# Attention, MLP and expert layer on one core: row turns with positions of their own, exponential and reciprocal moved

## The chip, the cores and the metric

The kernel runs on one core of a Trainium2 chip. The metric is the time of one execution on the device in microseconds (us); the median of three runs of the kernel before is 1187.47 us.

## What is computed

Three layers follow one another, all in fp32 (4 batches, 8 heads, 576 positions, head size 64, so 2304 tokens of width 512):

```python
scores = q @ k.T / sqrt(64)                      # attention, per batch and head, 576 x 576
kth = np.partition(scores, -32)[..., -32]        # keep the 32 largest of each row
p = softmax(np.where(scores >= kth, scores, -1e9))
x = heads_to_rows(p @ v)                         # 2304 x 512

h = x @ w_in                                     # MLP, 512 -> 2048 -> 512
g = np.where(h > 0, h, exp(min(h, 0)) - 1)       # ELU
x2 = g @ w_out

logits = normed(x2) @ normed(expert_emb).T / tau # 8 experts, one for each token
e = argmax(logits); gate = softmax(logits)[e]
out = gate * (relu(x2 @ w1[e]) @ w2[e])
```

## The kernel before

All engines run programs of their own, written out by hand, and meet at semaphores. Each engine executes its instructions in the order of its program.

**Slots.** Attention is cut into 144 tiles of 128 queries by 576 keys (36 for each batch: 16 of block 0, the first 256 query rows, and 20 of block 1, the other 320). The main loop has one slot `s` for each tile, and 8 more. A tile passes through the slots as a pipeline. TensorE makes scores two tiles ahead (`score`, L649 and L639; half 0 at the head of the slot, half 1 after the turn) and `prep` (L622) turns queries and keys of the next unit. ScalarE copies scores out of PSUM (`score_evac`, L949). VectorE finds the 32nd largest of a row with MAX8 and MATCH_REPLACE8 (L1218, L1227), and GpSimd prepares the halves for that. The rest is the softmax of an older tile: `drop` (ScalarE, L956), `mask` (GpSimd, L535), `expo` (ScalarE, L970, with the row's sum), `total` and `reciprocal` (VectorE, L1250, L1255), `divide` (GpSimd, L487). One slot later TensorE turns the probabilities (`turn`, L658, L659), ScalarE copies them (`turned`, L979), and TensorE multiplies them with the values (`weigh`, L678).

**ScalarE's order in a slot** is: scores half 0, `prep`, `expo`, `bias`, `x_high`, `drop`; then the MLP's first position; then `turned` and scores half 1; then the MLP's second position. `mask` of a tile is GpSimd's work in the slot before that tile's `expo`.

**MLP positions.** The MLP of a batch lies between the attention tiles of the next one. `mlp_schedule` lists 72 positions, two for each slot of a batch (position 2m at pos 0, before the turn; 2m+1 at pos 1, after it). For each of the two token blocks there are 16 hidden chunks (`hidden`, 12 matmuls, L701, in PSUM bank i % 2), then 4 output chunks (`down`, L710) cut into parts, so that a position holds one part. Hidden chunk `i` needs its bank free: ScalarE takes Relu and Exp of it (L1014, L1016) and VectorE the last step of the ELU (L1325). In the first batch the positions of block 0 start in slot 21 at a slower pace, and from slot 25 on a batch takes 36 slots. The last batch's positions from 38 on run after the main loop, without attention, with the routing of the expert layer placed by the slots in which its down products end (`DOWN_AT`, `EARLY`).

**Row turns.** The MLP's result lies transposed in `x2_t`. A `rows` operation turns one tile of it back: TensorE makes four transposes into PSUM bank 0 (L720) and the logits (eight columns, L727, into `prep_ps`, which `prep` uses too). ScalarE copies the rows into a free part of `g` (L1026), squares them in place for their norm (L1027, which frees bank 0 through `mlp_free`), copies the logits (L1030, which frees `prep_ps` through `logits_out`) and issues the store (L1032). Block 0's two turns stand in one position with hidden chunks 1 and 3 of block 1, block 1's three with hidden chunks 1, 3 and 5 of the next batch's block 0. The next hidden chunk after a turn is an even one and needs bank 0.

**The end.** Once all hidden chunks are done, expert weights are loaded and split by ScalarE and VectorE under the last down products, the routing of the finished tiles is worked out, and a loop over experts makes the output.

## Time and profile before

| | |
|---|---|
| median of three runs | 1187.47 us (1187.01 to 1190.32) |
| the profiled execution | 1188.81 us, of which the span in the profile is 1187.1 us |
| TensorE (PE) busy | 1112.9 us, 94% |
| VectorE (DVE) busy | 917.1 us, 77% |
| ScalarE (ACT) busy | 731.9 us, 62% |
| GpSimd (POOL) busy | 602.5 us, 51% |
| mean granted clock of TensorE | 0.973 of full speed |

The span begins with the first instruction and ends with the last. Busy time is the time in which an engine executes instructions of the program; the rest it waits. The ends of matmuls are modelled, so TensorE may be shown busy for a little longer than the next matmul's start. The attention and the MLP take the span up to about 850 us, the expert layer the rest; the attention starts alone, and the MLP joins it at about 120 us.

### The profile page before, as it was taken

The page shows a single profiled execution, that of the slowest core. Times are in us where ns is not written, and L with a number is a line of the kernel's source. Part 1 is how long each engine was busy: PE and PEld are TensorE (multiplying, and loading weights), DVE is VectorE, ACT ScalarE, POOL GpSimd, SP SyncE. Part 2 cuts the span into 40 slices and gives each one's busy share as a digit, 9 for nine tenths or more (in the row PEclk, how much of TensorE's full clock was granted, in tenths as well). Part 3 has the DMA queues.
Part 4 walks back from the last instruction along what each step waited for, and adds up shares of the span by engine and source line. Part 5 has one row for each costly group of instructions (what it writes and reads, how often), then busy time and mean ns, then how long its engine had stood idle before and what let it go on. Part 6 is the DMA issues. An engine that isn't in the chain of part 4 may idle for free.

```text
span 1187.1 us, 24896 instructions
## 1 busy us (share of the span) xinstructions
PE 1112.9 (94%) x7703; PEld 875.7 (74%) x7703; DVE 917.1 (77%) x3453; ACT 731.9 (62%) x1817; POOL 602.5 (51%) x704
## 2 busy tenths in 40 slices
PE   5566989999999999999999999999999999999997
PEld 2334777787678778768878876878977788888886
DVE  6899999879999979999987999993168555536341
ACT  5567885677678568768856866873453444535331
POOL 5687887657766656776665577663000121111211
PEclk9877899999999999999999999999999999999999
DMA  7302011110001120000111000000071365326301
GB/s 242 87 6 59 14 26 26 41 34 7 7 23 33 25 53 22 7 7 29 40 26 45 16 7 7 29 2 1 18 283 32 113 230 211 119 97 222 144 29 41
DMA packets 84009, 73.06 MB, mean 62 GB/s; under 512 B 60518, under 2 KB 64614, under 8 KB 83888
## 3 DMA queue, kind: packets, MB, share of 16 engines
q1 hardware_dynamic: 77712, 56.11, 15.3%
q0 software_dynamic: 3520, 10.75, 2.7%
q10 hardware_dynamic: 2656, 4.74, 1.1%
q8 instruction: 57, 0.93, 0.4%
q14 instruction: 64, 0.52, 0.1%
HBM read 62.14 MB, written 10.22 MB: 61 GB/s over the span
## 4 chain that ended last, share of the span: by engine, by line
PE 82%; ACT 4%; DVE 3%; issue 3%; POOL 2%; ACTq 0%; DVEq 0%; POOLq 0%
PE mlp L710 22%; PE mlp L701 17%; PE pv_ps L678 7%; PE sc L649 6%; PE tp L658 4%; PE tp L846 4%; PE tp L847 3%; PE sc L819 3%; PE tp L850 3%; PE sc L820 3%; PE sc L828 3%; PE mlp L803 2%; PE prep_ps L622 2%; PE tp L659 1%; DVE top L1218 1%
## 5 line engine op out<-in xcount | busy, mean ns | idle before, releaser
L535 POOL TENSOR_TENSOR probs<-scores,probs 128x576 f32<-128x576 f32 x144 | 204.0, 1417 | 221.3 <-ACT probs L956 211.8
L710 PE MATMUL mlp<-g,wout 128*128 128x320 f32 (+1 forms) x1024 | 276.9, 412 | 1.6 <-issue 1.6
L1218 DVE MAX8 top<-larger_of 128x8 f32<-128x288 f32 x576 | 247.0, 450 | 2.2
L710 PEld LDWEIGHTS mlp<-g,wout 128*128 128x128 f32 x1024 | 185.1, 190 | 63.2 <-issue 22.4
L1227 DVE MATCH_REPLACE8 larger_of<-top,larger_of 128x288 f32<-128x288 f32 x432 | 189.3, 444 | 0.0
L949 ACT COPY scores<-sc 128x288 f32<-128x288 f32 x288 | 103.6, 405 | 114.0 <-PE sc L649 98.5
L701 PE MATMUL mlp<-x_h,win_h 128*128 128x256 f32 (+1 forms) x512 | 164.1, 320 | 6.3 <-ACT mlp L1027 5.0
L701 PE MATMUL mlp<-x_h,win_l 128*128 128x256 f32 (+1 forms) x512 | 152.3, 297 | 0.0
L701 PE MATMUL mlp<-x_l,win_h 128*128 128x256 f32 (+1 forms) x512 | 152.1, 297 | 0.0
L1218 DVE MAX8 top<-smaller_of 128x8 f32<-128x288 f32 x288 | 129.1, 448 | 0.0
L502 POOL TENSOR_TENSOR smaller_of<-smaller_of,larger_of 128x288 int32<-128x288 int32 x144 | 115.0, 799 | 12.8 <-DVE larger_of L1214 1.7
L495 POOL TENSOR_TENSOR smaller_of<-scores 128x288 int32<-128x288 int32 x144 | 115.1, 799 | 12.2 <-ACT scores L949 11.6
L701 PEld LDWEIGHTS mlp<-x_h,win_h 128*128 128x128 f32 x512 | 97.9, 191 | 30.4 <-issue 20.0
L649 PE MATMUL sc<-k_t,q_t 64*64 64x288 f32 x1024 | 107.6, 467 | 11.5 <-DVE larger_of L1214 8.8
L979 ACT COPY probs_t<-tp 128x640 f32<-128x640 f32 x144 | 98.8, 686 | 30.2 <-PE tp L659 29.2
L487 POOL TENSOR_SCALAR probs<-probs,rowrec 128x576 f32<-128x576 f32 x144 | 107.6, 747 | 14.5 <-DVE rowrec L1255 14.2
L970 ACT ACTIVATE probs<-probs,negmax 128x576 f32<-128x576 f32 x144 | 112.8, 783 | 3.1 <-POOL probs L535 1.3
L678 PE MATMUL pv_ps<-probs_t,vals 128*64 128x128 f32 (+3 forms) x1600 | 106.1, 283 | 7.4 <-ACT probs_t L979 4.5
L956 ACT ACTIVATE probs<-scores,thr 128x576 f32<-128x576 f32 x144 | 111.9, 777 | 0.0
L658 PE MATMUL tp<-ident,probs 128*128 128x128 f32 x576 | 91.6, 284 | 21.2 <-POOL probs L487 21.2
L678 PEld LDWEIGHTS pv_ps<-probs_t,vals 128*64 128x64 f32 (+1 forms) x1600 | 87.2, 146 | 31.2 <-issue 22.3
L578 POOL DMA_INDIRECT out_rows<-y_now,scatter_ids x21 | 21.4, 1020 | 163.1 <-DVE y_now L1472 150.5
(226 smaller groups left out, 2139.7 us busy)
## 6 DMA issues: line engine op xcount, KB each, us to landing
w_exp<-in_moe_w SPq DMA_DIRECT2D x16, 2048.0 KB, 13.3
raw_q<-in_q SPq DMA_DIRECT2D x64, 64.0 KB, 2.2
raw_k<-in_k SPq DMA_DIRECT2D x32, 128.0 KB, 2.3
vals<-in_v SPq DMA_DIRECT2D x32, 128.0 KB, 2.4
g<-in_moe_w_in SPq DMA_DIRECT2D x8, 512.0 KB, 4.8
wout<-in_moe_w_out SPq DMA_DIRECT2D x1, 4096.0 KB, 17.6
x_rows<-g ACTq DMA_DIRECT2D x12, 256.0 KB, 2.0
x_rows<-g ACTq DMA_DIRECT2D x8, 192.0 KB, 2.1
```

Of the source, the lines that this page charges most:

```text
L495: pool.tensor_tensor(smaller_of[:, T % 2, :].bitcast(I32), s_[:, 0:HS], s_[:, HS:S], ALU.add).then_inc(summed_up, 1)
L502: pool.tensor_tensor(m_, m_, larger_of[:, T % 4, :].bitcast(I32), ALU.subtract).then_inc(folded, 1)
L535: pool.tensor_tensor(pr, scores[:, T % NSC, :], pr, ALU.subtract).then_inc(mask_done, 1)
L649: mm = pe.matmul(sc[n % 2][at:at + D, 0:HS], q_t[of, u % 2, g_ * P + at:g_ * P + at + D], k_t[of, j, keys], start=True, stop=True)
L658: pe.transpose(tp[:, c * P:(c + 1) * P], probs[:, T % 3, c * P:(c + 1) * P], ident[:, :])
L678: mm = pe.matmul(pv_ps[of, 0:n], vals[rows_, j, c, of], probs_t[rows_, buf, at:at + n], start=(c == 0), stop=(c == NCH - 1))
L701: mm = pe.matmul(mlp_ps[bank_][:, 0:NB[blk]], wp[:, c, i * P:(i + 1) * P], xp[blk][:, c * NB[blk]:(c + 1) * NB[blk]], start=(k_ == 1), sto ...
L710: mm = pe.matmul(mlp_ps[bank_][:, 0:NB[blk]], wout[:, c, i * P:(i + 1) * P], g[:, c * NB[blk]:(c + 1) * NB[blk]], start=(c == 0), stop=(c ...
L956: act.activation(probs[:, T % 3, 0:S], scores[:, T % NSC, :], ACT.Relu, bias=thr[:, T % 2, 1:2], scale=-BIG).then_inc(dropped, 1)
L970: act.activation(probs[:, T % 3, 0:S], probs[:, T % 3, 0:S], ACT.Exp, bias=negmax[:, T % 3:T % 3 + 1], scale=SCALE, accum_out=rowsum[:, T ...
L1218: ins = dve.max(ranks(T, half, 8 * r, 8 * r + 8), folds(T, half))
L1227: chain.mark(dve.match_replace(out=w_, in_to_replace=ranks(T, half, 8 * r, 8 * r + 8), in_values=w_, imm_value=NEG), ("without", T, half, r))
```

## The change

Six edits, all of order; no operation is added or dropped.

1. Block 0's row turns (in block 1's hidden phase) become positions of their own, behind hidden chunks 3 and 9 in place of 1 and 3: positions 36 (pos 0 of m = 18) and 43 (pos 1 of m = 21).
2. To keep 72 positions, block 1's four down products have 6, 5, 6 and 5 parts in place of 6 each; block 0's stay at 4 each.
3. Block 1's row turns stay in a hidden chunk's position, now that of chunks 3, 7 and 11 in place of 1, 3 and 5.
4. ScalarE copies a turn's logits before it squares the rows, not after.
5. ScalarE's `expo` goes to the head of its slot, before scores half 0 and `prep`.
6. On VectorE `total` and `reciprocal` move behind the tile's last MAX8, `reciprocal` behind `scaled`.

```diff
@@ -289,16 +289,19 @@
         def mlp_schedule():
 
 
-            BEHIND = ((1, 3), (1, 3, 5))
-            PARTS = (4, 6)
+            BEHIND = ((3, 9), (3, 7, 11))
+            PARTS = ((4, 4, 4, 4), (6, 5, 6, 5))
             positions = []
             for blk in range(2):
                 for i in range(FC):
 
                     extra = [("rows", 1 - blk, BEHIND[1 - blk].index(i), 0, 1)] if i in BEHIND[1 - blk] else []
-                    positions.append([("hidden", blk, i, 0, 1)] + extra)
+                    if blk:
+                        positions += [[("hidden", blk, i, 0, 1)]] + [[op] for op in extra]
+                    else:
+                        positions.append([("hidden", blk, i, 0, 1)] + extra)
                 for d in range(KD):
-                    positions += [[("down", blk, d, part, PARTS[blk])] for part in range(PARTS[blk])]
+                    positions += [[("down", blk, d, part, PARTS[blk][d])] for part in range(PARTS[blk][d])]
 
 
             used, by_act, chunk, numbered = [0, 0], [0, 0], [0, 0], []
@@ -1024,10 +1027,10 @@
                         tok = S * (mb - blk) + blk * NB[0] + off
                         wait(act, mlp_done[0], N)
                         act.copy(row(i, rows_), mlp_ps[0][0:rows_, :]).then_inc(row_ready, 1)
+                        wait(act, logits_done, tile + 1)
+                        act.copy(raw_logits[0:rows_, tile, :], prep_ps[0:rows_, 0:E]).then_inc(logits_out, 1)
                         act.activation(mlp_ps[0][0:rows_, :], mlp_ps[0][0:rows_, :], ACT.Square,
                                        accum_out=sumsq[0:rows_, tile:tile + 1]).then_inc(mlp_free[0], 1)
-                        wait(act, logits_done, tile + 1)
-                        act.copy(raw_logits[0:rows_, tile, :], prep_ps[0:rows_, 0:E]).then_inc(logits_out, 1)
                         wait(act, row_ready, tile + 1)
                         act.dma_start(x2_dram[tok:tok + rows_, :], row(i, rows_)).then_inc(x2_out, 16)
 
@@ -1054,14 +1057,14 @@
                 u, t = place(s, TPU)
                 nxt = unit(u + 1)[1] if u + 1 < NU else None
                 G = scored_in(s)
+                if 0 <= s - 3 < NT:
+                    expo(s - 3)
                 if G is not None:
                     score_evac(G, 0)
                 if nxt == 0 and t in (0, 1):
                     prep(u + 1, t)
                 if nxt == 1 and t in (1, 3):
                     prep(u + 1, t // 2)
-                if 0 <= s - 3 < NT:
-                    expo(s - 3)
                 if 0 <= s - 1 < NT:
                     bias(s - 1)
                 if 0 <= s - 5 < NT and ends_group(s - 5):
@@ -1300,17 +1303,17 @@
                     meet(old)
                 if new is not None:
                     without(new, 1, 0)
+                if old is not None:
+                    threshold(old)
+                if new is not None:
+                    chain.until(("without", new, 1, 0))
+                    eight(new, 1, 1)
                 if summed is not None:
                     total(summed)
                 if old is not None:
-                    threshold(old)
+                    scaled(old)
                 if summed is not None:
                     reciprocal(summed)
-                if new is not None:
-                    chain.until(("without", new, 1, 0))
-                    eight(new, 1, 1)
-                if old is not None:
-                    scaled(old)
                 if weighed is not None:
                     x_low(weighed)
                 for step in mlp_steps(s, 0):
```

## Rows read from the trace of the kernel before

**Rows 1.** The page, part 1: busy us, share of the span, instructions.

```profile
PE 1112.9 (94%) x7703; PEld 875.7 (74%) x7703; DVE 917.1 (77%) x3453; ACT 731.9 (62%) x1817; POOL 602.5 (51%) x704
```

**Rows 2.** Busy time by stretch: lead-in; batch 1's block 1, hidden, then down products.

```profile
core 0: us, PE busy (x) PEld busy (x) DVE busy (x) ACT busy (x) POOL busy (x), PEclk, DMA share, GB/s
47.47:99.24 51.77, 32.67 (x242) 21.11 (x241) 48.66 (x206) 33.23 (x88) 43.87 (x47) 0.70 0.11 31
430.11:480.40 50.29, 48.40 (x411) 42.25 (x409) 43.71 (x174) 39.27 (x103) 29.76 (x32) 1.00 0.11 30
480.40:540.92 60.52, 60.52 (x413) 41.17 (x412) 58.97 (x253) 40.06 (x106) 44.28 (x48) 1.00 0.04 8
```

**Rows 3.** Waits of TensorE after 226 us: releaser, us in total, times, longest.

```profile
PE mlp L701 <- ACT mlp L1027: 5.0, 8, 0.9
PE prep_ps L622 <- ACT raw_logits L1030: 2.7, 3, 1.0
```

**Rows 4.** Waits of VectorE from 40 to 120 us.

```profile
DVE rowsum L1250 <- ACT probs L970: 3.4, 7, 0.8
```

**Rows 5.** Timeline, 66.4 to 73.0 us: start, us, engine, line [idle before <-releaser].

```profile
67.84 0.70 ACT L949 COPY scores<-sc 128x288 f32<-128x288 f32 x2 [3.55 <-PE sc L649]
...
68.43 0.79 ACT L970 ACTIVATE probs<-probs,negmax 128x576 f32<-128x576 f32 x1
...
69.34 0.15 DVE L1250 TENSOR_SCALAR rowsum<-rowsum 128x1 f32<-128x1 f32 x1 [0.50 <-ACT probs L970]
...
69.44 0.79 ACT L956 ACTIVATE probs<-scores,thr 128x576 f32<-128x576 f32 x1
...
70.31 1.41 POOL L535 TENSOR_TENSOR probs<-scores,probs 128x576 f32<-128x576 f32 x1 [1.64 <-ACT probs L956]
...
71.69 0.75 POOL L487 TENSOR_SCALAR probs<-probs,rowrec 128x576 f32<-128x576 f32 x1
...
72.50 0.90 PE L658 MATMUL tp<-ident,probs 128*128 128x128 f32 x3 [3.20 <-POOL probs L487]
```

**Rows 6.** Timeline, 36 to 40.5 us.

```profile
36.47 0.69 PE L622 MATMUL prep_ps<-ident,raw_q 128*128 128x128 f32 x2 [5.86 <-DMA raw_k<-in_k]
...
38.36 0.15 DVE L1250 TENSOR_SCALAR rowsum<-rowsum 128x1 f32<-128x1 f32 x1 [3.12 <-ACT probs L970]
```

**Rows 7.** Waits of VectorE from 120 to 226 us.

```profile
DVE rowsum L1250 <- ACT probs L970: 2.0, 3, 0.8
```

**Rows 8.** Timeline, 446.5 to 451.7 us: batch 1's second row turn.

```profile
446.84 0.60 PE L720 MATMUL mlp<-ident,x_t 128*128 128x128 f32 x4
...
447.28 0.96 PE L727 MATMUL prep_ps<-emb_t,x_t 128*128 128x8 f32 x8
...
447.89 0.57 ACT L1026 COPY g<-mlp 128x512 f32<-128x512 f32 x1
...
448.35 0.59 ACT L1027 ACTIVATE mlp<-mlp 128x512 f32<-128x512 f32 x1
...
449.00 0.79 ACT L970 ACTIVATE probs<-probs,negmax 128x576 f32<-128x576 f32 x1
449.11 0.41 PE L701 MATMUL mlp<-x_h,win_h 128*128 128x320 f32 x1 [0.87 <-ACT mlp L1027]
...
449.86 0.77 ACT L956 ACTIVATE probs<-scores,thr 128x576 f32<-128x576 f32 x1
...
450.97 0.60 PE L658 MATMUL tp<-ident,probs 128*128 128x128 f32 x4
```

**Rows 9.** Timeline of TensorE, 359 us: hidden 6 after block 1's third turn.

```profile
359.26 0.39 PE L701 MATMUL mlp<-x_h,win_h 128*128 128x256 f32 x1 [0.23 <-ACT mlp L1027]
```

**Rows 10.** The page, part 6: a row tile's store, KB, median us to landing.

```profile
x_rows<-g ACTq DMA_DIRECT2D x12, 256.0 KB, 2.0
```

**Rows 11.** Timeline of VectorE, 905 to 907 us: the last logits.

```profile
906.41 0.17 DVE L1524 COPY raw_logits<-prep_ps 128x8 f32<-128x8 f32 x1 [1.33 <-PE prep_ps L779]
```

**Rows 12.** TensorE by stretch around batch 2's first turn: us, busy, granted clock, DMA.

```profile
640.00:650.00 10.00, 8.98 (x73) 0.83 0.39 99
```

## The prediction

> **What bounds the kernel now.** I read the page's busy times first. TensorE is busy 94% of the span, VectorE 77% [rows 1]. That is an average over two regimes, so next I took busy times by stretch [rows 2]. In the lead-in (slots 6 to 16, before any MLP work) VectorE is busy 48.7 of 51.8 us and TensorE 32.7: VectorE is the bound there. In a later batch TensorE is busy 48.4 of 50.3 us while block 1's hidden products run and 60.52 of 60.52 while its down products run. There VectorE is idle 6.6 and 1.6 us, and that costs nothing. So a faster order on VectorE or ScalarE can pay only in the lead-in and in the first batch up to about 226 us; later only TensorE's own idle time can be won or lost. The waits list says what that idle time is: after 226 us its largest items are both behind the row turns, 5.0 us on the Square (L1027) and 2.7 us on the logits' copy (L1030) [rows 3].
>
> **Exponential first, reciprocal last.** In the lead-in VectorE's only regular wait is `total` (L1250) on the exponential: 3.4 us in 7 waits, one for each pair of slots [rows 4]. One pair shows why [rows 5]. ScalarE stands idle for 3.55 us until TensorE's scores arrive at 67.84, copies them (0.70), and only then starts the exponential, at 68.43; `total` waits 0.50 for it. The exponential's own input was ready before: its mask is a step of the slot before on GpSimd, and ScalarE was idle. Put first, it runs in that idle time. On VectorE, `total` moves behind one MAX8, so even an exponential that is some 0.4 us late no longer stops the engine. All seven waits should go: -3.4 us.
>
> Is another chain then the limit? The loop of the same rows is scores copied, exponential, drop (69.44), mask (70.31, after a GpSimd wait on the drop), divide (71.69), TensorE's turn (72.50, after 3.20 us of waiting), product with the values, next scores. Two slots take 10.35 us by it (51.77 us for ten slots, [rows 2]). Without the exponential's 0.88 us (68.43 to 69.31) it is 9.5 us, and VectorE's own work is 48.66 / 5 = 9.7 us. So VectorE becomes the limit, and the gain is its waits, not the 0.88. The reciprocal, placed later by a MAX8 (0.44) and the small steps, is due when the mask ends; in these rows the mask ends at 71.72, 2.2 us after `total` ended, so the move is covered. Where the mask is early, the divide waits up to 0.5 us more; TensorE's turn is a step later, and I cost it at nothing, 0.5 us at worst.
>
> The first such wait is 3.12 us [rows 6], but behind it stands an input transfer: TensorE waits 5.86 us for raw keys until 36.47, ScalarE's `prep` and `bias` stand behind that, and VectorE's next slot waits for the bias. Bounds: 0 and 3.1. I take 0.6, the distance by which drop and mask can move up. Between 120 and 226 us `total` waits 2.0 us in three places [rows 7], most of them where TensorE is already dense; bounds 0 and 2.0, I take 0.6. Part sum: -3.4 - 0.6 - 0.6 = -4.6 us (bounds -1.5 and -6.5). After 226 us the new order moves ScalarE's work earlier under products that run anyway: 0.
>
> **Block 0's row turns, own positions 36 and 43.** Before, they stand behind hidden 1 and 3 in the same odd position. There ScalarE gets to the row copy straight after the hidden chunk's two steps: hidden 3 ends where the transposes start, 446.84, and the row copy starts 1.05 us later, 447.89. From the copy's start to TensorE's next product (449.11) it is 1.22 us; transposes and logits occupy TensorE for 1.4, so it waits 0.87 [rows 8]. The first of the two waits about 0.9 too, on the logits' copy (2.7 us in three batches, [rows 3]). Per batch 1.8, in three batches 5.3.
>
> After, the first turn follows hidden 3 as position 36. That is an even one, so for ScalarE it is behind the head of the next slot: exponential, bias and drop, 449.00 to 450.63 or 1.63 us [rows 8]. Row copy at 1.05 + 1.6 = 2.6 us after hidden 3; then 1.22, and 0.1 for the logits' copy that now stands before the Square: bank 0 is free at about 3.9. TensorE has transposes and logits (1.4) and one turn of probabilities, about 0.5 (0.60 with its modelled end, [rows 8]), and is then at hidden 4, which needs bank 0: it waits 2.0 us. The second turn (position 43, odd) has the next slot's hidden 10 right behind it, with no score or `prep` in between; ScalarE has two copies of about 0.7 each before the row copy, TensorE a turn and a score. Nearest row 0.87, at most 1.3 with both copies late; I take 1.1. Per batch 3.1, in three batches 9.3: +4.0 us (bounds +1 and +5).
>
> **Block 1's turns** stay in their odd positions but go from hidden 1, 3, 5 to 3, 7, 11. The one behind hidden 5 made TensorE wait 0.23 us [rows 9], in three batches 0.7. Behind 3 and 7 a product with the values follows (1.3 us), behind 11 a score and a `prep`. All cover it: -0.7 (bounds 0 and -1.1). The rows' stores, issued on ScalarE's own queue, move along; they have to land before a later hidden chunk overwrites the rows, block 1's three positions on and block 0's two. A position is 2.8 us (110.8 us for 40, [rows 2]) and a store lands in about 2 us [rows 10], so both are covered, block 0's by some 2 us once copy and wait are taken off.
>
> **The last batch.** Its two turns of block 0 have no attention around them; each waits for the Square as before (what [rows 3] leaves of 5.0 after three of 0.87 and three of 0.23 is 1.7, two of 0.85), and 0.1 longer with the logits' copy ahead: +0.2. The down products in 6, 5, 6, 5 parts are the same matmuls; the routing steps placed by their ends come 2 to 3 chunks (1.1 to 1.7 us) later. What hides that is VectorE's 1.33 us of slack before the last logits [rows 11]; if it is gone, up to 0.5 us.
>
> **The clock.** In two of three batches the granted clock falls to its lower level at the first row turn (mean 0.83 over 10 us, so 1.7 us of full-speed time lost each, [rows 12]), after transposes, eight-column logits and an idle wait. The profiled execution holds both. The new waits stand at similar places with fewer small products around them; between none and all six could fall. I take one: -1.7.
>
> A page of the notes speaks against this part. The Trainium skill, "TensorE: Matmul & The Clock Gate", section "A second HAM failure mode: psum-queue depth-cycling", says that idling briefly but often between groups of products is enough to lose the clock again and again. By that rule every new wait would cost a dip; by the trace two of the three first turns did and none of the second ones, with nearly the same wait, did.
>
> **Sum.** Profiled execution 1188.8 us (span 1187.1, 1.7 around it; 1.3 above the median, about one dip of the clock). 1188.8 - 4.6 + 4.0 - 0.7 + 0.2 - 1.7 = 1186.0 us.
>
> **Rivals.**
> (a) The first turn's wait is not 2.0 us but as before, because ScalarE has done exponential, bias and drop ahead of hidden 3's steps. For it: ScalarE often idles. Against: its queue is in order, and hidden 3's Relu stands before them. 1186.0 - 3.0 = 1183.0.
> (b) No dip of the clock at the row turns: 1186.0 - 1.7 = 1184.3.
> (c) The change does not do what it says: the exponential, first in its slot, waits for the mask, and the lead-in keeps its pace. For it: the divide and mask in [rows 5] leave GpSimd little room. Against: ScalarE's 3.55 us of idle time. 1186.0 + 4.6 = 1190.6.
> (d) Slower: the clock falls at each new wait. Place: TensorE at hidden 4 and hidden 10 of three batches; price 1.7 us each instead of one in all; six give 1186.0 + 8.5 = 1194.5. It decides from four on (1191.1).
>
> **How the numbers follow.** About 0.3%, 3.6 us, is what a measurement of this kernel can tell from no change: faster is below 1183.9, slower above 1191.0. Chances: forecast 0.40 (own range 1184 to 1188.5), (a) 0.17, (b) 0.18, (c) 0.15, (d) 0.10. Faster takes (a) and most of (b), whose time lies just beside the bound and falls under it with slightly shorter waits, 0.32 together; slower is (d), 0.10; the rest is the same, 0.58. With the bounds of the lead-in and of the waits the range is 1181.5 to 1191.0; it leaves out most of (d) and the far ends of (a) and (c).
>
> **What would show it.** In the changed profile: no waits of `total` on the exponential between 40 and 120 us and the tenth slot some 3 us earlier; hidden 4 and hidden 10 waiting about 2.0 and 1.1 us on the Square in three batches, none on the logits' copy; a granted clock below full in one of the six places; the part from the last hidden product to the end as long as before. Wrong would be a pair of slots still at 10.3 us, a wait at hidden 4 under 1 us, or four or more dips.

## The result, and the profile after

The changed kernel takes 1180.9 us (median of 13 runs, 1180.34 to 1185.56) against 1188.56 us of the kernel before in the same series (13 runs, 1186.48 to 1193.12): a ratio of 0.9932, interval 0.992 to 0.9945. So it is 0.7% faster. The prediction was 1186.0 us, no measurable change, with a range down to 1181.5: the time lies below the range.

The profiled execution's span is 1178.8 us, 8.3 less than before. In the changed kernel a line from the middle of the file on is three higher (L701 is L704, L1250 is L1253) and the Square of a row turn is L1032. The page, part 1, answers [rows 1]:

```profile
PE 1105.8 (94%) x7703; PEld 873.2 (74%) x7703; DVE 924.5 (78%) x3453; ACT 739.0 (63%) x1817; POOL 603.5 (51%) x704
```

The lead-in, slots 6 to 16, answers the first line of [rows 2] (us, then busy us of each engine with instructions, granted clock, DMA share, GB/s):

```profile
45.69:95.46 49.77, 33.45 (x243) 21.44 (x241) 49.32 (x208) 34.57 (x90) 44.18 (x47) 0.70 0.13 35
```

Ten slots take 49.77 us instead of 51.77, and VectorE is busy for 49.32 of them: it is the limit now, almost without a gap. Of its waits from 40 to 120 us ([rows 4]: 3.4 us on the exponential) one is left, on no other engine:

```profile
DVE top L1221 <- issue: 0.3, 1, 0.3
```

TensorE's waits from 222 us on answer [rows 3]. The logits' copy is gone from the list and the Square has doubled. The second line is new: before the transposes of block 1's turns behind hidden 7 and 11, TensorE waits 0.20 and 0.60 us in each of three batches.

```profile
PE mlp L704 <- ACT mlp L1032: 10.1, 9, 1.8
PE mlp L723 <- issue: 2.4, 6, 0.6
```

The list names no releaser, but the timeline shows one. These transposes need bank 0, and they start 0.10 us after VectorE has ended its last step of the even hidden chunk that held the bank:

```profile
366.22 0.41 DVE L1328 SCALAR_TENSOR_TENSOR g<-g,mlp 128x256 f32<-128x256 f32 x1
...
366.73 0.51 PE L723 MATMUL mlp<-ident,x_t 128*96 128x128 f32 x3 [0.60 <-issue]
```

One of the nine waits for the Square in detail, batch 1's first turn of block 0 (timeline: start, us, engine, line, idle before and releaser), and TensorE behind the second turn of the same batch:

```profile
437.99 0.76 ACT L973 ACTIVATE probs<-probs,negmax 128x576 f32<-128x576 f32 x1
...
438.66 0.27 PE L662 MATMUL tp<-ident,probs 128*96 128x128 f32 x1
...
438.84 0.76 ACT L959 ACTIVATE probs<-scores,thr 128x576 f32<-128x576 f32 x1
...
439.50 0.56 ACT L1029 COPY g<-mlp 128x512 f32<-128x512 f32 x1
...
440.03 0.59 ACT L1032 ACTIVATE mlp<-mlp 128x512 f32<-128x512 f32 x1
...
440.78 0.64 PE L704 MATMUL mlp<-x_h,win_h 128*128 128x320 f32 x1 [1.85 <-ACT mlp L1032]
...
463.33 0.41 PE L704 MATMUL mlp<-x_h,win_h 128*128 128x320 f32 x1 [0.85 <-ACT mlp L1032]
```

As predicted, exponential (437.99) and drop (438.84) stand on ScalarE between hidden 3 and the row copy (439.50); TensorE has ended its last logits and one turn of probabilities by 438.93 and waits for the Square, 1.85 us at hidden 4 and 0.85 at hidden 10, in each of three batches.

**Where the 8.3 us come from.** I compared the starts of the last turn matmul of each slot (L659, in the changed kernel L662), which mark the slots in both traces, and cut the span in four stages. Block 0's slots of a batch are the first 16 (hidden and down products), block 1's the rest:

| stage | predicted, us | measured, us |
|---|---|---|
| start to batch 0's 17th slot (230 us before) | -4.6 | -5.1 |
| block 1's hidden and down slots with block 0's turns, three batches, clock included | +4.0 and -1.7 | +1.9 |
| block 0's hidden and down slots with block 1's turns, three batches | -0.7 | -3.6 |
| end of the attention to the end | +0.2 | -1.4 |

The lead-in's sum was right within 0.5 us, but part of that is luck. By places its terms are off by 0.9 to 1.6 us and cancel: -1.8 up to slot 6 (predicted -0.6), -4.3 from there to slot 20, at 120 us (-3.4), and +1.0 from there to the 17th slot of batch 0 (-0.6). And one profile does not fix this stage so closely: two kernels below, whose lead-in is that of the kernel before, reach the 17th slot 0.7 us (the exponential first in block 0's hidden slots) and 1.7 us (the row turns alone) earlier than its profile does. The turns' sign was right. The largest error is the third stage, 2.9 us; the fourth, 1.6, is one fall of the clock.

### The profile page after: what moved, and what is told of

It is laid out like the page before. It is cut to its first block, busy times and chain, and to the rows that moved or that the text cites. A ratio compares the mean times of both kernels' runs of the same rounds, so it can differ in the third digit from the quotient of the medians.

```text
span 1178.8 us, 24895 instructions
## 1 busy us (share of the span) xinstructions
PE 1105.8 (94%) x7703; PEld 873.2 (74%) x7703; DVE 924.5 (78%) x3453; ACT 739.0 (63%) x1817; POOL 603.5 (51%) x704
## 4 chain that ended last, share of the span: by engine, by line
PE 81%; DVE 9%; issue 4%; ACT 3%; SPq 1%; DMA 0%; POOL 0%; ACTq 0%; DVEq 0%; POOLq 0%
PE mlp L713 21%; PE mlp L704 17%; PE pv_ps L681 6%; PE sc L652 6%; PE tp L661 4%; PE tp L849 4%; DVE top L1221 3%; PE tp L850 3%; PE tp L853 3%; PE sc L822 3%; PE sc L831 3%; PE sc L823 3%; DVE larger_of L1230 3%; PE prep_ps L625 2%; PE mlp L806 2%
## 5 line engine op out<-in xcount | busy, mean ns | idle before, releaser
L704 PE MATMUL mlp<-x_h,win_h 128*128 128x256 f32 (+1 forms) x512 | 165.0, 322 | 12.0 <-ACT mlp L1032 10.1
L704 PE MATMUL mlp<-x_h,win_l 128*128 128x256 f32 (+1 forms) x512 | 152.6, 298 | 0.0
L704 PE MATMUL mlp<-x_l,win_h 128*128 128x256 f32 (+1 forms) x512 | 152.4, 298 | 0.0
L1221 DVE MAX8 top<-smaller_of 128x8 f32<-128x288 f32 x288 | 131.7, 457 | 0.0
L704 PEld LDWEIGHTS mlp<-x_h,win_h 128*128 128x128 f32 x512 | 97.9, 191 | 31.5 <-issue 17.8
L681 PE MATMUL pv_ps<-probs_t,vals 128*64 128x128 f32 (+3 forms) x1600 | 103.6, 278 | 6.9 <-ACT probs_t L982 3.9
L661 PE MATMUL tp<-ident,probs 128*128 128x128 f32 x576 | 92.4, 285 | 17.9 <-POOL probs L490 17.9
L681 PEld LDWEIGHTS pv_ps<-probs_t,vals 128*64 128x64 f32 (+1 forms) x1600 | 85.1, 143 | 29.9 <-issue 21.9
```

Of the source, the lines that this page charges most:

```text
L661: pe.transpose(tp[:, c * P:(c + 1) * P], probs[:, T % 3, c * P:(c + 1) * P], ident[:, :])
L681: mm = pe.matmul(pv_ps[of, 0:n], vals[rows_, j, c, of], probs_t[rows_, buf, at:at + n], start=(c == 0), stop=(c == NCH - 1))
L704: mm = pe.matmul(mlp_ps[bank_][:, 0:NB[blk]], wp[:, c, i * P:(i + 1) * P], xp[blk][:, c * NB[blk]:(c + 1) * NB[blk]], start=(k_ == 1), sto ...
L1221: ins = dve.max(ranks(T, half, 8 * r, 8 * r + 8), folds(T, half))
```

## Experiments

Each kernel was timed in five rounds with the kernel before on the same chip; the kernel before stood at 1187.5 to 1189.0 us in these series. I first asked which of the three parts (exponential, reciprocal, row turns) carries the gain, and where.

### The exponential alone

```diff
+                if 0 <= s - 3 < NT:
+                    expo(s - 3)
                 if G is not None:
                     score_evac(G, 0)
...
-                if 0 <= s - 3 < NT:
-                    expo(s - 3)
```

> The kernel before with one edit: the exponential is first in ScalarE's slot; VectorE's order and the row turns stay as they were. Theory A (the exponential's place made the gain, in two stages): in the lead-in about -5 us, as in the changed kernel, because the exponential runs in ScalarE's idle time; and in each of three batches about -1 us more in the slots with block 0's hidden products, because ScalarE, no longer holding the exponential back, reaches drop and Relu some 0.7 us earlier and TensorE's products stop waiting for VectorE's half of the hidden work. -5 - 3 = -8 us against the kernel before, 1180.5 of 1188.5 (ratio 0.9935), give or take 1.7 for a dip of the clock. Theory B (the row turns' new places made the half that came after the lead-in): -5 us only, ratio 0.996. Theory C (the exponential alone still stops `total`, which stands before the MAX8, and the reciprocal's move is needed): -2 us or less, ratio 0.998 or more, with waits of `total` on the exponential left between 40 and 120 us.

Measured: 1177.98 us (1175.79 to 1179.67), ratio 0.9915 (0.990 to 0.9929): -11.0 us, more than the whole change gives. So the other two parts together cost about 3 us. It is more than theory A gave as well (8, give or take 1.7); its two places hold. In the profile the lead-in gives -6.5 us by batch 0's 17th slot, block 0's hidden slots -0.8 in each of three batches, and there is one fall of the clock less. VectorE's wait of 1.4 us in two places, on the scores' copy, is all that it has left between 40 and 120 us, and ten slots take 47.80 us with VectorE busy 47.44:

```profile
47.23:95.03 47.80, 31.91 (x242) 19.79 (x241) 47.44 (x205) 34.08 (x89) 43.31 (x47) 0.75 0.13 35
```

Theory B (the gain after the lead-in is the row turns') falls, and C as well: the wait of `total` is gone.

### The exponential first in the lead-in alone

The same edit, but the exponential goes first only where `s < START`.

> The exponential is first in ScalarE's slot only in the slots before the batches begin (up to about 142 us); from there on it stands where it stood. It splits the gain by stage. Theory A: only the lead-in's part comes, about -5 us, ratio 0.996 (give or take a dip of the clock), and the slots of block 0's hidden products keep the step times of the kernel before; so it is about 3 us slower than the kernel that has the exponential first throughout. Rival: all of the exponential's gain is in the lead-in, and what differs later is the row turns' and the clock's: the two kernels agree within 1 us.

Measured: 1183.07 us (1180.53 to 1186.46), ratio 0.9959 (0.9943 to 0.9975). The lead-in's part comes as expected (-6.5 us by batch 0's 17th slot), block 0's slots of batches 1 to 3 take as long as in the kernel before (within 0.01 us), and the kernel is 5.1 us slower than with the exponential first throughout. In the profiles, which are 4.0 us apart, 2.3 of that are block 0's slots and 1.5 a fall of the clock at a row turn. These are the first and the 17th slot of batch 1 (the turn's last matmul), first with the exponential in the lead-in only:

```profile
334.91 0.27 PE L659 MATMUL tp<-ident,probs 128*96 128x128 f32 x1
427.36 0.27 PE L659 MATMUL tp<-ident,probs 128*96 128x128 f32 x1
```

and then throughout:

```profile
334.69 0.27 PE L659 MATMUL tp<-ident,probs 128*96 128x128 f32 x1
426.38 0.27 PE L659 MATMUL tp<-ident,probs 128*96 128x128 f32 x1
```

92.45 us against 91.69. Where the 0.76 come from, at one place of batch 1 (timeline of ScalarE, VectorE and TensorE; the line of `total` is L1252 here). The exponential in the lead-in only:

```profile
357.33 0.70 ACT L949 COPY scores<-sc 128x288 f32<-128x288 f32 x2 [1.11 <-PE sc L649]
...
358.37 0.78 ACT L970 ACTIVATE probs<-probs,negmax 128x576 f32<-128x576 f32 x1
...
359.27 0.15 DVE L1252 TENSOR_SCALAR rowsum<-rowsum 128x1 f32<-128x1 f32 x1 [0.76 <-ACT probs L970]
...
359.52 0.78 ACT L956 ACTIVATE probs<-scores,thr 128x576 f32<-128x576 f32 x1
...
360.60 0.42 ACT L1016 ACTIVATE g<-g 128x256 f32<-128x256 f32 x1
...
361.05 0.42 DVE L1327 SCALAR_TENSOR_TENSOR g<-g,mlp 128x256 f32<-128x256 f32 x1 [0.82 <-ACT g L1016]
...
364.12 0.41 DVE L1327 SCALAR_TENSOR_TENSOR g<-g,mlp 128x256 f32<-128x256 f32 x1
...
364.38 0.27 PE L659 MATMUL tp<-ident,probs 128*96 128x128 f32 x1
...
364.68 0.36 PE L701 MATMUL mlp<-x_h,win_h 128*128 128x256 f32 x1
```

and the same place with the exponential first throughout:

```profile
358.53 0.78 ACT L956 ACTIVATE probs<-scores,thr 128x576 f32<-128x576 f32 x1
...
359.61 0.42 ACT L1016 ACTIVATE g<-g 128x256 f32<-128x256 f32 x1
...
360.06 0.42 DVE L1325 SCALAR_TENSOR_TENSOR g<-g,mlp 128x256 f32<-128x256 f32 x1 [0.90 <-ACT g L1016]
...
363.13 0.41 DVE L1325 SCALAR_TENSOR_TENSOR g<-g,mlp 128x256 f32<-128x256 f32 x1
...
364.15 0.27 PE L659 MATMUL tp<-ident,probs 128*96 128x128 f32 x1
...
364.18 0.36 PE L701 MATMUL mlp<-x_h,win_h 128*128 128x256 f32 x1
```

ScalarE waits 1.11 us for scores with the exponential's input ready, copies scores and `prep`'s blocks, and only then does the exponential. So drop, Relu and Exp of the hidden chunk come 0.99 us later on the clock of the trace, 0.76 once the 0.23 are taken off by which this batch began later. VectorE waits for that Exp (361.05 against 360.06), and from there on it has no slack in which to catch up:

```profile
361.10:379.00 17.90, 17.33 (x161) 14.68 (x160) 17.85 (x73) 15.72 (x43) 13.37 (x15) 1.00 0.13 29
```

It is busy 17.85 of 17.90 us (third number of busy time). So its step of the next hidden chunk's ELU ends at 364.53 instead of 363.54, and TensorE's hidden chunk, which needs that bank, starts at 364.68, 0.30 after the start of the turn's last matmul; without the delay it starts 0.03 after it. No idle time is shown on TensorE there, because the turn's modelled end reaches to the chunk's start. So by the distance from start to start this chunk loses 0.27 us, the next one (367.41) 0.30 and the first down product (378.29) 0.14: some 0.7 of the 0.76 us. `total` itself, whose waits from 226 to 850 us fall from 32.7 us in 28 to 7.9 in 6, is a witness more than a cause: VectorE has to wait for the Exp behind it in both kernels, and its listed waits in that stretch add up to 85.1 us in one and 83.4 in the other.

### The exponential first in block 0's hidden slots alone

```diff
+                if s >= START and (s - START) % TB < FC // 2 and 0 <= s - 3 < NT:
+                    expo(s - 3)
```

(and in its old place elsewhere)

> The kernel before, with the exponential first in ScalarE's slot only in the 16 slots of each batch that hold block 0's hidden products; lead-in and all other slots as before. It isolates the part that the prediction put at nothing. Theory A (in these slots VectorE has next to no slack, so a wait of `total` on the exponential makes its half of the hidden work late, and TensorE's next hidden or down product with it): 0.7 to 0.8 us in each of three batches, -2.3 us, about 1186.3 of 1188.6, ratio 0.998, give or take a fall of the clock (1.5 us); between the first and the last of these slots of a batch the trace shows 0.5 to 0.8 us less. Rival (the gain of the later slots needs the lead-in's changed pace, or is the clock's): within 0.5 us of the kernel before, and the slots keep their step times.

Measured: 1182.7 us (12 runs, 1180.58 to 1186.41), ratio 0.9961 (0.9947 to 0.9976): -4.8 us, faster by more than either theory had it. The edit covers eight slots of a batch, which hold the 16 hidden chunks, and not 16 slots as the expectation has it. In the profile the lead-in ends where it did before (-0.26 us at batch 0's first slot). Block 0's slots give -0.76, -0.76 and -0.77 us in batches 1 to 3, all of it within those eight: 2.3 us together, as theory A had it. Batch 0's give -0.4, which proves nothing, for the kernel with the exponential first in the lead-in alone has the same -0.4 there without the edit. Most of the rest of this profile's 6.2 us is the clock, which did not fall at any row turn in it, against two falls before (3.1 us by the slots' starts). The windows where it fell before, here (columns as above):

```profile
230.00:240.00 10.00, 8.63 (x79) 6.98 (x79) 7.38 (x33) 6.89 (x19) 4.78 (x5) 1.00 0.32 84
636.00:646.00 10.00, 8.98 (x84) 7.55 (x83) 6.71 (x27) 7.02 (x20) 4.88 (x6) 1.00 0.34 87
```

### VectorE's edit alone

```diff
-                if summed is not None:
-                    total(summed)
                 if old is not None:
                     threshold(old)
-                if summed is not None:
-                    reciprocal(summed)
                 if new is not None:
                     chain.until(("without", new, 1, 0))
                     eight(new, 1, 1)
+                if summed is not None:
+                    total(summed)
                 if old is not None:
                     scaled(old)
+                if summed is not None:
+                    reciprocal(summed)
```

> The kernel before with VectorE's edit alone: `total` and `reciprocal` stand after the threshold and the second MAX8 of the slot, the reciprocal last. Theory A: `total` then no longer waits for the exponential (3.4 us in seven waits go), but the exponential, drop, mask and divide stay as late as they were, so the loop over the same rows through ScalarE, GpSimd and TensorE keeps a pair of slots at 10.3 us and VectorE waits elsewhere instead: within 1.5 us of the kernel before, ratio 0.9988 to 1.001. Rival (VectorE's own work sets the lead-in, as the prediction said, and its seven waits are the gain): -3.4 us, ratio 0.997, and the tenth slot of the lead-in comes 3 us earlier.

Measured: 1191.56 us (11 runs, 1189.01 to 1192.93), ratio 1.0017 (1.0006 to 1.0029): slower, outside both. The waits of VectorE between 40 and 120 us did not go, they moved, to the next step that needs ScalarE, with the sum and count that `total` has in [rows 4]:

```profile
DVE larger_of L1214 <- ACT scores L949: 3.4, 7, 0.6
```

And GpSimd's divide waits twice as long for the reciprocal (30 to 850 us; first the kernel before, then this one):

```profile
POOL probs L487 <- DVE rowrec L1255: 14.2, 18, 1.4
```

```profile
POOL probs L487 <- DVE rowrec L1255: 30.9, 40, 1.9
```

### Exponential and reciprocal without the row turns

> The exponential first in ScalarE's slot and VectorE's edit (`total` and `reciprocal` behind the threshold and the second MAX8, the reciprocal last), with the row turns as before. Theory A (the reciprocal's move costs something whether or not the exponential is early, because divide, the turn of the probabilities and all behind them come later; alone it cost 2.0 us, and the changed kernel is 1.4 us behind the kernel with the exponential alone at the end of the lead-in): +1.5 to +3 us on the kernel with the exponential alone (1177.98), so 1179.5 to 1181, ratio 0.992 to 0.9935. Rival (with the exponential early the divide no longer waits for the reciprocal, so its move is free, as the prediction had it): 1177 to 1178.5, ratio 0.9905 to 0.9915.

Measured: 1184.41 us (1180.16 to 1185.84), ratio 0.9961 (0.9944 to 0.9978): 6.4 us slower than the exponential alone, more than either theory had. In the profiles, which are 7.5 us apart, 2.5 of it are the lead-in, about 0.6 in each of three batches the slots after it, and 3.3 two more falls of the clock. So the reciprocal's move costs in this company too; the divide waits 13.7 us for it with the exponential alone, and here

```profile
POOL probs L487 <- DVE rowrec L1255: 35.1, 38, 1.9
```

### The row turns alone

> The row turns' part alone: block 0's turns as positions of their own behind hidden 3 and 9, block 1's behind 3, 7 and 11, the logits' copy before the Square, down products in 6, 5, 6, 5 parts; the exponential and the reciprocal stand as before. Theory A: hidden 4 and hidden 10 wait about 1.9 and 0.9 us on the Square in each of three batches instead of 1.8 together, and block 1's third wait of 0.2 goes: +1 to +2.5 us before the clock, and one dip of the clock more or less (1.7 us) either way: 1187 to 1192 of 1188.5, ratio 0.999 to 1.003. Theory B (the row turns' new places made the gain after the lead-in): -3 us, ratio 0.9975 or less.

Measured: 1191.35 us (1190.18 to 1195.91), ratio 1.0029 (1.0012 to 1.0046). The time is within theory A. Hidden 4 waits 1.85 us as in the changed kernel; hidden 10 waits 1.17, more than the 0.9 expected:

```profile
468.30 0.41 PE L704 MATMUL mlp<-x_h,win_h 128*128 128x320 f32 x1 [1.17 <-ACT mlp L1032]
```

Block 1's turns gain nothing in batches 1 and 2 without the early exponential (+0.1 us each by the slots' starts): the wait of 0.23 us behind them is gone, but the new ones before their transposes are 0.65 and 1.02 us here. The clock falls at both turns of batches 1 and 2 (four stretches of 10 us; the third number from the end is the granted clock):

```profile
440.00:450.00 10.00, 8.15 (x65) 7.66 (x61) 8.01 (x32) 6.41 (x17) 6.82 (x8) 0.83 0.16 47
464.00:474.00 10.00, 8.84 (x58) 8.01 (x57) 8.89 (x38) 7.33 (x21) 7.42 (x8) 0.83 0.07 27
648.00:658.00 10.00, 8.15 (x63) 7.38 (x65) 8.14 (x33) 5.84 (x16) 6.26 (x8) 0.83 0.14 43
672.00:682.00 10.00, 8.83 (x60) 7.87 (x60) 9.35 (x41) 7.03 (x19) 7.39 (x8) 0.83 0.07 27
```

### Exponential and row turns, without VectorE's edit

> The changed kernel without VectorE's edit: exponential first and the new row turns, `total` and `reciprocal` where they stood. Theory A (the three parts nearly add: exponential -10, reciprocal +2, row turns +2 to +3): about 2 us faster than the changed kernel (1180.9), 1178 to 1180, and slower than the exponential alone (1177.98) by 0.5 to 2.5. The row turns' waits are as in the changed kernel, 1.85 us at hidden 4 and 0.85 at hidden 10 in each of three batches. Rival (the reciprocal's late place is what lets the row turns' slots pass, so the parts belong together): 1181 or more.

Measured: 1180.29 us (1179.51 to 1181.85), ratio 0.9935 (0.9922 to 0.9949): 0.6 us below the changed kernel, a difference that the intervals do not separate. It lies between the two expectations, just above theory A's range. Its profile has three falls of the clock at hidden 4, the changed kernel's two, and that hides 1.5 us. The row turns cost 2.3 us beside the exponential.

### Block 0's turns back in their old places

The changed kernel, and the same without VectorE's edit, with

```diff
-            BEHIND = ((3, 9), (3, 7, 11))
+            BEHIND = ((1, 3), (3, 7, 11))
```

tied to the odd positions as before, down products in 6 parts; the logits' copy stays ahead of the Square.

> The changed kernel with block 0's turns put back where they stood: tied to the odd positions of hidden 1 and hidden 3, down products in 6 parts; the exponential, the reciprocal, the logits' copy ahead of the Square and block 1's turns as in the changed kernel. It measures the term of the prediction that gave block 0's turns +4.0 us. Theory A (the term's sign is right: positions of their own cost the difference of the waits, 2.7 us a batch against some 1.8 or, with the logits' copy first, 1.0 to 1.8): 3 to 5 us faster than the changed kernel (1180.9), 1176 to 1178, a fall of the clock more or less (1.5 us) aside. Rival (the new positions cost nothing, since TensorE made up the wait later): 1180 or more.

> The exponential first, the logits' copy ahead of the Square, block 1's turns behind 3, 7 and 11, block 0's turns tied behind hidden 1 and 3 as before, `total` and `reciprocal` as before. Against the kernel with the exponential and all the row turns' edits (1180.29) it is block 0's term without the reciprocal. Theory A (positions of their own cost the difference of the waits, 2.7 us a batch against 1.0 to 1.4): 1.3 to 1.7 us a batch, so 1175 to 1176.5, a fall of the clock more or less (1.5 us) aside; and about 1.5 to 3 us faster than the exponential alone (1177.98), for the logits' copy ahead of the Square shortens the first turn's wait and block 1's third wait is gone. Rival (block 0's places make no difference): 1179 or more.

Measured: 1179.58 us (1176.72 to 1181.79), ratio 0.9923 (0.9906 to 0.9939) for the first, 1.3 us below the changed kernel: inconclusive, between the two expectations. Its profile gains 4.0 us in block 1's slots, 1.5 of them a fall of the clock fewer, and loses 1.5 to a fall in the expert layer that the changed kernel's profile has not. The second, without the late reciprocal: 1173.0 us (1171.79 to 1174.28), ratio 0.9875 (0.9852 to 0.9898), 7.3 us below its counterpart (1180.29) and 5.0 below the exponential alone. By the slots' starts block 1's slots take 8.1 us less in the profile: 3.4 are shorter waits (8.1 us of waiting against 4.7), and the rest is about the price of the three falls of the clock that the counterpart's profile has at these turns and this one has not. So the own positions cost what the waits say, and in these two profiles the clock on top.

### The turn's evacuation ahead of ScalarE's slot

```diff
+                turn_ahead = any(op[0] == "rows" and op[1] == 0
+                                 for step in mlp_steps(s, 0) for op in mlp_at(*step[1:]))
+                if turn_ahead:
+                    for step in mlp_steps(s, 0):
+                        mlp(*step)
                 if 0 <= s - 3 < NT:
                     expo(s - 3)
```

(and not a second time behind `drop`); once on the changed kernel, once with VectorE's order as before.

> The changed kernel, with one thing different: where a row turn of block 0 stands first in a slot, ScalarE does its row copy, logits' copy and Square ahead of the slot's exponential, score copy, bias and drop instead of behind them. Theory A (hidden 4 waits 1.85 us because the turn's evacuation stands behind the head of ScalarE's slot): hidden 4 waits 0.3 to 0.8 us in each of three batches, so -3 to -4.5 us on the changed kernel, and the two falls of the clock at hidden 4 (1.5 us each) may go as well: 1174 to 1178, ratio 0.9885 to 0.9915. Rival (the wait is set by TensorE's own transposes and logits, or ScalarE is late anyway with hidden 3's Relu): the wait stays above 1.5 us and the time at 1180 to 1182; or what ScalarE then does late stops someone else by as much.

> The changed kernel with the row turn's evacuation ahead of the head of ScalarE's slot, and `total` and `reciprocal` where they stood before. Theory A (the reciprocal's move costs something in every company: 2.0 us alone, 6.4 beside the exponential with some falls of the clock in it, 0.6 beside the exponential and the row turns): 1 to 3 us faster than with the reciprocal last (1174.15), 1171 to 1173.2, and the divide's waits on the reciprocal fall from more than 15 us to less than 10. Rival (beside the row turns the reciprocal's place makes no difference): 1173.5 to 1175.

Measured: 1174.15 us (1173.5 to 1176.03), ratio 0.9887 (0.9872 to 0.9902), and 1171.86 us (1171.11 to 1172.93), ratio 0.9858 (0.9843 to 0.9872). Theory A holds in both. The place of the wait of 1.85 us in the first of them:

```profile
436.78 0.47 ACT L1019 ACTIVATE g<-g 128x320 f32<-128x320 f32 x1
437.15 0.57 ACT L1029 COPY g<-mlp 128x512 f32<-128x512 f32 x1
...
437.68 0.60 ACT L1032 ACTIVATE mlp<-mlp 128x512 f32<-128x512 f32 x1
...
438.28 0.77 ACT L973 ACTIVATE probs<-probs,negmax 128x576 f32<-128x576 f32 x1
438.44 0.42 PE L704 MATMUL mlp<-x_h,win_h 128*128 128x320 f32 x1 [0.34 <-ACT mlp L1032]
```

The row copy follows the hidden chunk's Exp at once, the exponential comes after the Square, and hidden 4 waits 0.34 us. No fall of the clock is left at a turn in the first profile, one in the second, at hidden 10 of batch 0. The reciprocal's place is worth 2.3 us here, about as much as by itself (2.5 by the medians), and the divide's waits for it fall from 20.8 us to 7.5.

### Turns where TensorE has other work behind them

```diff
+            BEHIND = ((5, 9), (3, 7, 11))
```

tied as before, with the exponential first and the logits' copy ahead of the Square, VectorE as before.

> The exponential first, the reciprocal as before, the logits' copy before the Square; block 0's turns tied to the odd positions of hidden 5 and hidden 9 (no positions of their own, down products in 6 parts as before) and block 1's behind 3, 7 and 11. Behind hidden 5 a product with the values and a score follow on TensorE before the next hidden chunk, behind hidden 9 a turn of queries or keys and a product with the values. Theory A (what a row turn costs is set by what TensorE has between it and the next hidden chunk): the waits of 0.87 and 0.9 us per batch of the kernel with the exponential alone fall to 0.5 or less together, and block 1's 0.2 goes: -4 us and no fall of the clock at these turns (there is one, 1.5 us): 1172 to 1175.5, ratio 0.986 to 0.9885. Rival (the places make no difference; the waits just move, for ScalarE's evacuation is the bound wherever the turn stands): 1177 to 1179, with waits on the Square and the logits' copy of some 1.8 us per batch.

Measured: 1171.87 us (1170.82 to 1174.86), ratio 0.9867 (0.985 to 0.9884). Theory A, just below its range of 1172 to 1175.5. TensorE's waits from 222 us on:

```profile
PE mlp L720 <- issue: 2.6, 6, 0.6
PE mlp L701 <- ACT mlp L1029: 2.0, 3, 0.9
PE prep_ps L622 <- ACT raw_logits L1028: 1.0, 3, 0.3
```

The 2.0 us are two waits of the last batch, where no attention stands beside the turns, and one of 0.2; the logits' copy costs 0.3 a batch. The first line stands ahead of transposes: 0.53 us a batch at block 1's third turn, and 0.2 to 0.6 at block 0's first. This kernel and the one with the turn's evacuation ahead and VectorE's order as before beat the kernel before by some 16.5 us and the changed kernel by 9.

## Why the prediction was wrong, by its steps

**What bounds the kernel.** Right for the lead-in, wrong for what it said of later: that the two engines' order pays only there. [rows 2] has block 1's slots, where VectorE is idle 6.6 and 1.6 us; block 0's hidden slots I had not looked at. VectorE is busy 83.57 of 92.45 us there (third number of busy time, batch 1 of the kernel before):

```profile
342.98:435.43 92.45, 91.23 (x762) 74.50 (x760) 83.57 (x351) 66.55 (x180) 58.88 (x64) 1.00 0.13 32
```

That looks like slack too, but it comes in a few waits, and behind such a wait stand 17.9 us without a gap, so that a later Relu on ScalarE comes out at TensorE as 0.14 to 0.30 us three times over. And I searched for TensorE's idle time in the list of waits, where two of these three stops do not appear. The Trainium skill has a warning that bears on it, on the page "Perfetto Trace Analysis", section "Identifying the Most-Contended Engine": TensorE's matmul busy share is not a good measure of how close it is to its limit, because pipelined instructions look smaller in the trace. The trace agrees that the share is no measure, though here the matmul's modelled end looks too long: TensorE shows no idle time at a start that came 0.30 us after the start of the turn's last matmul in place of 0.03. The distance from start to start of the same two instructions would have shown it.

**"After 226 us the new order: 0".** This is the step that failed most: the early exponential gives -2.3 us after 226 us, in the kernel with the exponential alone and in the one where the edit stands in these slots only. By differences of the third stage between profiles, the row turns beside it give about -1.7 (predicted -0.7) and the late reciprocal takes 0.4 back: together the -3.6.

**The lead-in, -4.6.** The size was nearly right (-5.1), but as the sum of two parts that I had not separated: the exponential gives -6.5, and the reciprocal's place takes 1.4 to 2.5 back. Ten profiles agree on the second: batch 0's 17th slot comes 6.5 to 7.6 us earlier than in the kernel before in the six with the exponential first in the lead-in and the reciprocal as before, 4.1 to 5.1 in the four with both edits. The prediction credited the seven waits to both edits. Alone, VectorE's edit removes none of them, and the exponential's removes all. That VectorE's own work becomes the limit at 9.7 us for two slots was right: 47.44 / 5 = 9.5 with the exponential alone.

**The reciprocal, "nothing, 0.5 us at worst".** Wrong. It costs 2.5 us alone and 2.3 beside the turned-ahead evacuation, and the divide's wait for it grows from 14.2 to 30.9 us. I had looked at one pair of slots in which the mask ended 2.2 us after `total`; over the whole attention the divide already waited for the reciprocal in 18 places. The list of GpSimd's waits had that, and the prediction made no use of it.

**Block 0's turns, +4.0.** The mechanism was right and place for place: 1.85 and 0.85 us against 2.0 and 1.1. With these the term is 3 x 2.7 - 5.3 = +2.8. What the slots show is +1.9. Of the 0.9 between them 0.76 is a wait that the prediction did not count: ahead of batch 0's first transposes (L720, at 232.77 us before), which the changed kernel does not have. The clock has no part in it, for this stage holds two falls before and two after. That rival (a) came nearest in time is by accident: the wait did not stay as before.

**Block 1's turns, -0.7.** The wait of 0.23 us behind them went as predicted, but the term had nothing for the wait ahead of their transposes, 0.20 and 0.60 us in the changed kernel: behind hidden 7 and 11 the turn asks for bank 0 before VectorE has done with it. Those waits are 0.65 and 1.02 us with the row turns alone; with the early exponential beside them the first is gone and the second is 0.53. So what the new places give hangs on how late VectorE is: +0.1 us a batch in batches 1 and 2 without the early exponential, -0.4 with it. In batch 3 they give 0.5 us more in both; the cause of that stays open.

**The last batch** came as predicted, its turns at 0.90 and 0.91 us against 0.85.

**The clock.** Predicted: one of the two falls at the row turns goes, -1.7. There are still two, at hidden 4 of batches 1 and 2:

```profile
436.00:446.00 10.00, 8.15 (x65) 7.12 (x63) 7.76 (x30) 5.89 (x16) 5.21 (x6) 0.83 0.13 40
641.00:651.00 10.00, 8.15 (x65) 6.95 (x64) 7.76 (x30) 5.92 (x16) 4.82 (x6) 0.83 0.09 31
```

The one that is gone stood in the expert layer, at 928 us before, where nothing was changed. So the number was right and the place wrong. In the profile with the row turns alone the clock fell in four of six places, which is rival (d), and that kernel is slower than the one before. The page "TensorE: Matmul & The Clock Gate" of the Trainium skill, section "A second HAM failure mode: psum-queue depth-cycling", has frequent short idling between groups of matmuls cost the clock. The count below agrees for the waits of 1.85 us (7 of 9 places); of the 75 places with shorter waits 62 kept the clock.

**What stays open.** The reciprocal cost 6.4 us in one company and 0.6 in another, by medians; two falls of the clock more and one less account for most of it in the profiles, but why the clock falls in one execution and not in another is not settled. Block 0's old places gave 1.3 us beside the late reciprocal and 7.3 without it, of which I can name only the clock's part and the waits. And the logits' copy ahead of the Square and block 1's turns were in no run by themselves.

## What to carry to other kernels

Put first in an in-order engine's slot what has its inputs already; everything that waits for a neighbour goes behind it. Moving the waiting instruction instead, on the engine that waits, only hands the wait to the next one, and whoever needs its result gets it later. Before calling a delay free, follow what is queued behind it to the bound engine, and measure that engine from start to start, not by its idle time. An evacuation that frees the only bank of the next product belongs ahead of the slot's other work, or the product needs other matmuls between.

## What the runs showed of the hardware that I had not expected

The same wait costs the clock in one execution and not in the next. Batch 2's first row turn, the same instructions on TensorE with the same wait (1.02 us on the logits' copy), with the exponential first in the lead-in only, and then throughout:

```profile
632.00:642.00 10.00, 8.98 (x70) 7.59 (x68) 5.67 (x24) 5.95 (x18) 3.72 (x4) 0.83 0.31 82
```

```profile
632.00:642.00 10.00, 8.98 (x83) 7.55 (x83) 7.04 (x29) 6.73 (x19) 5.41 (x7) 1.00 0.36 91
```

TensorE is busy 8.98 of 10 us in both; the clock is at its lower level (1.2 of 2.4 GHz) for 3.4 us in one, which follows from 0.83 over 10 us (1.5 us lost by the slots' starts), and never in the other. Counted over one profile of each of the 14 kernels, at block 0's two turns of three batches, by TensorE's wait behind the turn: with 1.85 us the clock fell in 7 of 9 places, with 0.43 to 1.17 us in 12 of 61, with 0.35 or less in 1 of 14. The length of the wait is not all of it: in the six kernels with block 0's turns and the logits' copy in their old places it fell at 9 of 18 first turns (0.63 or 1.02 us) and at none of 18 second ones (0.87 us). Shortening such a wait from 1.85 to 0.34 was worth 6.7 us here (1180.9 to 1174.15), of which 3 x 1.5 = 4.5 are the waits themselves; the rest, 2.2, is less than the 3.0 that the two falls of the changed kernel's profile cost.
